# Polar step of a gated linear attention: one reciprocal per element in place of two, and other slots for its steps and for the norm's

## The edit

The polar step takes one reciprocal per element, of the product (mag0 + eps) * (mag0 + |re|), and gets both wanted reciprocals from it by multiplications; the correction of the square root goes over into both. `S1` and `S2` are new names for scratch in the first halves of QP and KP. The sign of `re` is moved into `im` by bit operations, ScalarE takes over the square of `re`, the absolute values and the rounding of the turns (a copy from PSUM with a bias), and the cosine is a sine of the absolute fraction with a bias of a right angle, in place of a half-angle sine and a square. `last` holds -1 in place of 1. Each step has its own slot. In the norm the sum moves a slot earlier on VectorE (3 to 2) and the squares one later on ScalarE (2 to 3), the mean's matmul goes from slot 5 to 4, the root from 6 to 5, the reciprocal from 7 to 6, and its correction from 8 to 10. TensorE's sums over time go from slots 20 and 22 to 19 and 21. Of VectorE's `polar` the diff shows below only what is there after, as additions; everything in `polar` and `polar_products` that is not shown is gone.

```diff
...
             def polar(u, slot):
+                def dve_done(step):
+                    act.wait_ge(pol_v, V_ALL * u + step)
                 if slot == 0:
                     act.wait_ge(a_in, 64 * u + 64)
-                    wait(act, pol_g, G_ALL * u)
+                    wait(act, rotated, G_ALL * u)
+                    nc.scalar.activation(T1[:], AR[:], ACT.Square).then_inc(pol_a, 1)
+                    act.wait_ge(a_in, 64 * u + 64)
+                    wait(act, rotated, G_ALL * u)
                     nc.scalar.activation(T2[:], AI[:], ACT.Square).then_inc(pol_a, 1)
-                if slot == 3:
-                    act.wait_ge(pol_v, V_ALL * u + V_POWER)
+                if slot == 1:
+                    act.wait_ge(a_in, 64 * u + 64)
+                    wait(act, phase_sum, TPU * u)
+                    nc.scalar.activation(T3[:], AR[:], ACT.Abs).then_inc(pol_a, 1)
+                if slot == 4:
+                    dve_done(V_POWER)
                     nc.scalar.activation(T2[:], T1[:], ACT.Sqrt).then_inc(pol_a, 1)
-                if slot == 17:
-                    act.wait_ge(pol_g, G_ALL * u + G_RATIO)
-                    nc.scalar.activation(T3[:], T3[:], ACT.Arctan, scale=2.0).then_inc(pol_a, 1)
+                if slot == 6:
+                    act.wait_ge(pol_a, A_ALL * u + A_SQRT)
+                    wait(act, tr_ready, n_tr(TPU * u - TPU) + 2)
+                    nc.scalar.activation(S2[:], T2[:], ACT.Square).then_inc(pol_a, 1)
+                if slot == 13:
+                    dve_done(V_CORR)
+                    nc.scalar.activation(S2[:], S2[:], ACT.Copy, scale=-EPS, bias=1.0).then_inc(pol_a, 1)
+                if slot == 18:
+                    dve_done(V_RATIO)
+                    nc.scalar.activation(T3[:], S1[:], ACT.Arctan).then_inc(pol_a, 1)
+                if slot == 19:
+                    dve_done(V_DECAY)
+                    act.wait_ge(phase_sum, TPU * u + 1)
+                    nc.scalar.activation(T2[:, 0, :], pW[:, 0, 0:HD], ACT.Copy, bias=ROUND).then_inc(pol_a, 1)
+                if slot == 22:
+                    dve_done(V_DECAY)
+                    act.wait_ge(phase_sum, TPU * u + 2)
+                    nc.scalar.activation(T2[:, 1, :], pW[:, 1, 0:HD], ACT.Copy, bias=ROUND).then_inc(pol_a, 1)
                 if slot == 23:
-                    act.wait_ge(pol_v, V_ALL * u + V_FRAC1)
-                    nc.scalar.activation(T2[:], FR[:], ACT.Sin, scale=2 * SIN_PI).then_inc(pol_a, 1)
-                    nc.scalar.activation(T1[:], FR[:], ACT.Sin, scale=SIN_PI).then_inc(pol_a, 1)
-                    act.wait_ge(pol_a, A_ALL * u + A_HALFSIN)
-                    nc.scalar.activation(T1[:], T1[:], ACT.Square).then_inc(pol_a, 1)
+                    dve_done(V_FRAC1)
+                    nc.scalar.activation(T2[:], FR[:], ACT.Sin, scale=-2 * SIN_PI).then_inc(pol_a, 1)
+                    dve_done(V_FRAC1)
+                    nc.scalar.activation(T1[:], FR[:], ACT.Abs).then_inc(pol_a, 1)
+                    act.wait_ge(pol_a, A_ALL * u + A_ABSFRAC)
+                    nc.scalar.activation(T1[:], T1[:], ACT.Sin, scale=-2 * SIN_PI, bias=right_angle[:]).then_inc(pol_a, 1)
...
-                if slot == 2:
+                if slot == 3:
...
-                if slot == 6:
+                if slot == 5:
...
+                def act_done(step):
+                    dve.wait_ge(pol_a, A_ALL * u + step)
                 if slot == 0:
+                    act_done(A_SQIM)
+                    act_done(A_SQRE)
+                    stt(AI.bitcast(i32), AR.bitcast(i32), SIGN, AI.bitcast(i32), ALU.bitwise_and, ALU.bitwise_xor).then_inc(pol_v, 1)
+                if slot == 1:
+                    act_done(A_SQIM)
                     stt(T1[:], T1[:], 2.0 ** -110, T2[:], ALU.max, ALU.add).then_inc(pol_v, 1)
+                if slot == 3:
+                    done(V_SIGN)
+                    act_done(A_ABS)
+                    ts(AR[:], AR.bitcast(i32), 0, 0.5, ALU.is_lt, ALU.mult).then_inc(pol_v, 1)
+                if slot == 4:
+                    act_done(A_SQRT)
+                    act_done(A_ABS)
+                    tt(T3[:], T3[:], T2[:], ALU.add).then_inc(pol_v, 1)
+                if slot == 5:
+                    done(V_DEN0)
+                    wait(dve, tr_ready, n_tr(TPU * u - TPU) + 1)
+                    stt(S1[:], T2[:], EPS, T3[:], ALU.add, ALU.mult).then_inc(pol_v, 1)
+                if slot == 7:
+                    done(V_PROD)
+                    nc.vector.reciprocal(S1[:, 1, :HD // 2], S1[:, 1, :HD // 2]).then_inc(pol_v, 1)
+                if slot == 8:
+                    done(V_PROD)
+                    nc.vector.reciprocal(S1[:, 0, HD // 2:], S1[:, 0, HD // 2:]).then_inc(pol_v, 1)
+                if slot == 9:
+                    done(V_PROD)
+                    nc.vector.reciprocal(S1[:, 0, :HD // 2], S1[:, 0, :HD // 2]).then_inc(pol_v, 1)
+                if slot == 10:
+                    act_done(A_SQROOT)
+                    tt(T1[:], T1[:], S2[:], ALU.subtract).then_inc(pol_v, 1)
                 if slot == 11:
+                    done(V_PROD)
+                    nc.vector.reciprocal(S1[:, 1, HD // 2:], S1[:, 1, HD // 2:]).then_inc(pol_v, 1)
+                if slot == 12:
+                    done(V_RECIP3)
+                    done(V_REST)
+                    tt(S2[:], S1[:], T3[:], ALU.mult).then_inc(pol_v, 1)
+                if slot == 13:
+                    done(V_RMEPS)
+                    stt(T1[:], T1[:], 0.5, S2[:], ALU.mult, ALU.mult).then_inc(pol_v, 1)
+                    done(V_RMEPS)
+                    stt(S1[:], T2[:], EPS, S1[:], ALU.add, ALU.mult).then_inc(pol_v, 1)
+                    done(V_RDEN0)
+                    done(V_CORR)
+                    tt(T2[:], T2[:], T1[:], ALU.add).then_inc(pol_v, 1)
+                if slot == 14:
+                    done(V_CORR)
+                    tt(T3[:], T3[:], T1[:], ALU.add).then_inc(pol_v, 1)
+                    done(V_MAG)
+                    done(V_DEN)
+                    stt(T1[:], T3[:], -1.0, S1[:], ALU.mult, ALU.mult).then_inc(pol_v, 1)
+                    done(V_ERR)
+                    stt(S1[:], T1[:], 2.0, S1[:], ALU.add, ALU.mult).then_inc(pol_v, 1)
+                if slot == 15:
+                    done(V_RDEN)
+                    tt(S1[:], S1[:], AI[:], ALU.mult).then_inc(pol_v, 1)
+                if slot == 17:
+                    dve.wait_ge(qk_in, 64 * u + 64)
+                    tt(QK, QL.rearrange("p t x -> p (t x)"), KL.rearrange("p t x -> p (t x)"), ALU.mult).then_inc(pol_v, 1)
                 if slot == 18:
+                    act_done(A_ATAN)
                     done(V_FLIP)
+                    stt(T3[:], T3[:], 1.0 / PI, AR[:], ALU.mult, ALU.add).then_inc(pol_v, 1)
                 if slot == 19:
+                    act_done(A_LOSS)
+                    done(V_MAG)
+                    wait(dve, decays_doubled, TPU * u)
+                    stt(Rw, T2[:], float(np.float32(0.999)), S2[:], ALU.min, ALU.mult).then_inc(pol_v, 1)
                 if slot == 20:
+                    act_done(A_TURN0)
+                    stt(FR[:, 0, :], T2[:, 0, :], ROUND, pW[:, 0, 0:HD], ALU.subtract, ALU.subtract).then_inc(pol_v, 1)
+                if slot == 22:
+                    act_done(A_TURN1)
+                    stt(FR[:, 1, :], T2[:, 1, :], ROUND, pW[:, 1, 0:HD], ALU.subtract, ALU.subtract).then_inc(pol_v, 1)
+                if slot == 23:
                     done(V_DECAY)
+                    done(V_QK)
+                    tt(QL[:], QL[:], Rw, ALU.mult).then_inc(pol_v, 1)
+                    act_done(A_COS)
+                    done(V_QDECAY)
+                    wait(dve, tr_ready, n_tr(TPU * u - TPU + 0) + 1)
+                    tt(QP[:, 0, :, 0:D], heads(QL)[:, 0], heads(T1)[:, 0], ALU.mult).then_inc(rotated, 1)
+                    act_done(A_SIN)
+                    done(V_QDECAY)
+                    wait(dve, tr_ready, n_tr(TPU * u - TPU + 0) + 1)
+                    tt(QP[:, 0, :, D:D2], heads(QL)[:, 0], heads(T2)[:, 0], ALU.mult).then_inc(rotated, 1)
...
+                if slot == 24:
...
                     nc.vector.tensor_reduce(DG[:], QK.rearrange("p (n d) -> p n d", d=D), mybir.AxisListType.X, ALU.add).then_inc(pol_v, 1)
...
             def normalise(u, slot):
-                if slot == 3:
+                if slot == 2:
                     dve.wait_ge(squares, u + 1)
                     tt(X1[:, 0, :], X1[:, 0, :], X1[:, 1, :], ALU.add).then_inc(summed, 1)
...
-                if slot == 7:
+                if slot == 6:
                     dve.wait_ge(root, u + 1)
                     nc.vector.reciprocal(R1, R1).then_inc(norm, 1)
...
-                if slot == 8:
+                if slot == 10:
                     dve.wait_ge(norm, NV * u + 2)
...
-            def polar(u, slot, attended):
-                if slot in (20, 22):
...
+            def polar(u, slot):
```

(137 more changed lines are left out.)

3 lines of the change are left out of this document (removed).

## The computation

```python
mag = np.sqrt(a_re * a_re + a_im * a_im)
scale = np.minimum(mag, 0.999) / (mag + 1e-06)
a_re_n, a_im_n = (a_re * scale, a_im * scale)
for t in range(S):
    ar, ai = (a_re_n[:, :, t, :, None], a_im_n[:, :, t, :, None])
    new_re = ar * S_re - ai * S_im
    new_im = ar * S_im + ai * S_re
    kv = np.einsum('bhd,bhe->bhde', k[:, :, t], v[:, :, t])
    S_re, S_im = (new_re + kv, new_im)
    y[:, :, t] = np.einsum('bhd,bhde->bhe', q[:, :, t], S_re)
# x = y as rows of 384
rms = np.sqrt(np.mean(x * x, axis=-1, keepdims=True) + 1e-06)
xn = x / rms * rms_g
g = xn @ w_gate
x = (g * (1.0 / (1.0 + np.exp(-g))) * (xn @ w_val)) @ w_out
h = np.maximum(np.maximum(x @ w1, x @ w2), x @ w3)
out = h @ w_out2
```

## Where the time went without the edit

| | |
|---|---|
| measured, median of 3 | 1412.63 us (1410.33 to 1415.99) |
| the profiled execution | 1412.22 us, its span 1410.4 us |
| TensorE matmuls busy | 1271.4 us (90%) |
| VectorE busy | 983.5 us (70%) |
| ScalarE busy | 547.0 us (39%) |
| GpSimd busy | 152.7 us (11%) |
| mean granted TensorE clock | 0.972 |

### Profiler output for the unedited kernel

One profiled execution on the slowest core, in us unless ns is written; L12 is line 12 of the kernel. 1 busy time (PEld: TensorE's weight loads), 2 busy tenths in 40 slices (PEclk: granted clock), 3 DMA queues, 4 the chain that ended last, 5 costly groups with the idle time before them and its releaser, 6 DMA issues. The chain is left out here.

```text
span 1410.4 us, 30892 instructions
## 1 busy us (share of the span) xinstructions
PE 1271.4 (90%) x13032; PEld 1154.6 (82%) x13032; DVE 983.5 (70%) x1426; ACT 547.0 (39%) x1010; POOL 152.7 (11%) x210
## 2 busy tenths in 40 slices
PE   0878889898889989888998989899999999999999
PEld 0777778888788888878888888889899788888888
DVE  7687987979889797888979798896545233223222
ACT  2353336444354644345464344544334222222121
POOL 0162411110111111011111001111000000000000
PEclk9999999999999999999999999999999999999999
DMA  3613012030121203012120301201211210110000
GB/s 67 209 44 74 7 25 52 18 74 7 35 52 41 52 18 74 7 35 52 40 53 19 69 12 35 52 18 30 74 63 35 68 45 0 46 45 20 26 23 23
DMA packets 158394, 61.37 MB, mean 44 GB/s; under 512 B 127280, under 2 KB 156336, under 8 KB 158256
## 3 DMA queue, kind: packets, MB, share of 16 engines
q1 hardware_dynamic: 154800, 54.67, 15.6%
q10 hardware_dynamic: 3456, 4.72, 0.9%
HBM read 45.22 MB, written 14.16 MB: 42 GB/s over the span
## 5 line engine op out<-in xcount | busy, mean ns | idle before, releaser
L827 PEld LDWEIGHTS psum<-QK_T 96*64 96x64 f32 x4608 | 149.6, 140 | 95.0 <-DVE QK_T L668 79.7
L827 PE MATMUL psum<-QK_T 96*64 96x32 f32 x4608 | 165.8, 226 | 63.5 <-DVE QK_T L668 62.1
L1077 PE MATMUL psum<-wg_hi,w_hi 128*128 128x512 f32 x648 | 200.9, 391 | 3.2 <-DVE wg_hi L1042 3.2
L1048 DVE TENSOR_TENSOR max<-max,psum 128x512 f32<-128x512 f32 x36 | 24.8, 688 | 176.3 <-ACT max L1011 176.3
L1077 PEld LDWEIGHTS psum<-wg_hi,w_hi 128*128 128x128 f32 x648 | 122.3, 189 | 28.5 <-DVE wg_hi L1042 3.4
L882 PE MATMUL psum<-x_hi,wv_hi 128*128 128x256 f32 x432 | 133.8, 310 | 0.0
L882 PE MATMUL psum<-x_hi,wg_hi 128*128 128x256 f32 x432 | 132.4, 307 | 0.3 <-DVE x_lo L720 0.2
L897 PE MATMUL psum<-h_hi,wo_hi 128*128 128x256 f32 x432 | 128.8, 298 | 1.8 <-DVE h_lo L730 1.7
L1077 PE MATMUL psum<-wg_hi,w_lo 128*128 128x512 f32 x324 | 126.6, 391 | 0.0
L897 PE MATMUL psum<-h_lo,wo_hi 128*128 128x256 f32 x432 | 125.0, 289 | 0.0
L897 PE MATMUL psum<-h_hi,wo_lo 128*128 128x256 f32 x432 | 124.7, 289 | 0.0
(11 more groups left out here) (131 smaller groups left out, 2964.6 us busy)
## 6 DMA issues: line engine op xcount, KB each, us to landing
work<-in_a_re SPq DMA_DIRECT2D x24, 192.0 KB, 3.2
work<-in_a_im SPq DMA_DIRECT2D x24, 192.0 KB, 3.7
work<-in_q SPq DMA_DIRECT2D x24, 192.0 KB, 3.9
work<-in_k SPq DMA_DIRECT2D x24, 192.0 KB, 3.8
work<-in_v SPq DMA_DIRECT2D x24, 192.0 KB, 3.9
y_dram<-Y SPq DMA_DIRECT2D x48, 96.0 KB, 2.0
X<-y_dram SPq DMA_DIRECT2D x12, 384.0 KB, 3.5
x_dram<-X SPq DMA_DIRECT2D x12, 384.0 KB, 2.5
```

Of the source, the lines that this page charges most:

```text
L827: m = mm(pL[cols, l % 2, h * HALF:(h + 1) * HALF].rearrange("p (n x) -> p n x", x=x), KT[:, h, cols], QT[:, h, cols].rearrange("p (n two x ...
L1048: tt(M[:, j % 2, :], M[:, j % 2, :], pH[:, 3 * (j % 2) + 1, :], ALU.max).then_inc(max_done, 1)
L1077: m = mm(pH[:, 3 * (j % 2) + b, :], w, x[:, c, :], start=(n == 0), stop=(n == 3 * KC - 1))
```

## On the chip

The kernel now needs 2.8% less time.

The changed kernel takes 1371.63 us, the median of four runs (1370.32 to 1376.3); the kernel before took 1412.58 us beside it. The ratio is 0.972, with a 95% interval of 0.9694 to 0.9746. The profiled execution took 1376.3 us, its span 1374.5 us.

The account below looks back on a forecast made before the run. TensorE and VectorE were taken to share the limit, with 83 us of TensorE's waits as ceiling. 35 us over 11 units and 4 us from the lone polar step gave 1412.6 - 39, about 1374 us, range 1350 to 1398.

Parts of the forecast that it names:

- full-width reciprocals: Polar step on VectorE: taking two out saves 61.3 us in the sum, and 64.1 us of them are kept.
- The failed step: Level slots: polar work falls from about 10 to 4 us in slots 17 to 22; about 3.2 us per unit gained.
- the term put at nothing: The norm's moved steps: no gain counted, only a risk of VectorE's sum in slot 2 against ScalarE's squares in slot 3.
- the ceiling: Interleaved units: TensorE's waits for VectorE's in-place product of a level, 83 us in all, limit the gain.
- The lone polar step: Unit 0, before the interleaved units: TensorE waits 35.2 us for it; 4 us gain forecast.
- tight hand-offs: Interleaved units: VectorE stalls just ahead of a level's product, some 4.5 us per unit; about 1425 us, chance of slower 0.04.

## Review

### Why the time came out as forecast, and why the reason given for it held only in part

The forecast was 1374 us, and 1371.6 us was measured. The number held; the step that was to carry it held only in part.

**The main cause is how much VectorE work stands in single gaps between two products, and not how much VectorE has to do in all.** TensorE's levels wait for a product that VectorE makes in place, and VectorE takes its steps in a fixed order. Before, several long steps stood between two products of neighbouring slots, and TensorE waited 83.2 us; after, it waited 43.7 us. The changed kernel with 89 us of useless passes added, so that VectorE was busy 977.6 us as it was before (983.5), still took 1381.8 us, 31 us less than before. Its eleven units, from the first level of the first unit to that of the twelfth, took 889.2 us in the profile, against 889.8 us without the passes and 922.4 us before the change. With only the norm's six steps put back into their old slots the changed kernel took 1399.4 us, so these slots are worth 28 us, and with only the four correction passes of the norm put back from slot 10 to slot 8 it took 1385.7 us, about 14 us for 1.6 us of work a unit. Taking load out of a gap without a wait gives nothing there: the old kernel without its two full-width reciprocals of slots 13 and 14, 50 us lighter on VectorE, took 1408.6 us, a ratio of 0.9992 (0.9972 to 1.0012).

**The failed step.** The prediction added up the polar passes of all level slots: about 10 us a unit would fall to 4 us in slots 17 to 22, and the first half would lose about 2 us. From this it took 3.2 us a unit less waiting of TensorE. It gave the norm's moves nothing, and counted them only as a risk. The waits fell by 3.5 us a unit, but in other places:

- In slots 4 to 10 they fell from 3.48 to 1.74 us. With the norm alone back in its old slots they were 3.85 us, with all the new polar arithmetic in place. So this half of the gain is the norm's slots, the term put at nothing.
- In slots 17 to 23 they fell from 3.25 to 1.44 us, and stayed at 1.45 us with the norm back. So this half is the polar step's, as forecast. But the sum of its passes is not what counts: with 3.7 us of passes a unit put back into slots 18 to 20 the waits were 1.46 us. With the new arithmetic near the old slots, and the norm in its old ones, they were 2.46 us, and with its decay, sums over time and first rounding moved to their new slots as well 1.58 us. So fewer passes and other slots both had a part.

VectorE's busy time fell by 82 us, where 103 us were forecast. The full-width reciprocals are 61 us of it as foreseen, so the other passes shrank by 21 us and not by 42. As the norm's share was left out and the load's share set too high, it is partly luck that the sum came within 3 us.

**What held.** The waits of TensorE for a level's product were the ceiling, and about half of them went (39.5 of 83.2 us). The lone polar step brought 4.9 us of wait less, and the first level started 3.8 us earlier; 4 were forecast. Here the lighter arithmetic itself pays: without the two full-width reciprocals alone this wait fell from 35.2 to 30.8 us. ScalarE took 48 us more, 60 had been allowed for. That was not quite free, as TensorE's transposes now wait 8.2 us for its copy into QK_T, against 0.4 us before.

**The rival, tight hand-offs.** It did not make the changed kernel slow, but it is real. VectorE there waits 15.0 us in all for ScalarE's square of the new unit, between two units, where four added passes a unit left the average unit as it was (79.46 us both times). The kernel before had such a hand-off: VectorE waited 27.0 us for TensorE's sum over time, written in the same slot, and the changed kernel waits 6.5 us at these steps. With the new arithmetic put near the old slots, and ScalarE's rounding between TensorE's sum and VectorE's fraction in one slot, VectorE waited 37.5 us for it, and the kernel took 1450.9 us, 38 us more than before with 78 us less on VectorE. With the sum, the decay and the first rounding one slot earlier it took 1421.8 us. What was left shows as a wait of 2.5 us a unit behind three passes crowded into slot 4 (0.8 us before); this was that run's own choice, and it wasn't tried apart.

**The clock.** It is no part of the gain: between 60 and 1050 us the granted clock stood at half for 71.7 us before and 64.9 us after, and busy time on TensorE is about the same (1271.4 and 1273.3 us). It is a large part of what bad slots cost. With the arithmetic near the old slots these stretches sum to 143.4 us, and TensorE needed 1311.6 us for the matmuls that took 1271.4 us before. The clock fell right behind a wait of 2.49 us there. The Trainium skill, "TensorE: Matmul & The Clock Gate", What's actually happening, says that the gate follows how busy TensorE has been; the trace agrees, as the rate falls behind waits, though not behind each one.

**What stays open.** The old arithmetic in the new slots wasn't tried, so it isn't shown that two reciprocals would have fitted; only VectorE's total was restored, not the same passes. Apart from the 4 us of the lone polar step, the share of the lighter load is not measured by itself: the 89 us of added passes cost about 10 us, with intervals that overlap (ratio 0.9787, 0.9732 to 0.9842, against 0.972, 0.9694 to 0.9746), but they stood where VectorE had time. Of the norm's 28 us, about 14 belong to the correction; the others weren't divided between the reciprocal and the earlier sum, mean and root. Why 0.7 us a unit more pass between two units wasn't isolated either. In a unit looked at, ScalarE's queue held two squares of the polar step, 0.83 us each, between its copies of the transposed q and k, where the kernel before had one, and TensorE waited 0.52 us there.

### What to carry to other kernels

Where two engines hand a buffer back and forth every few microseconds, look at each gap between two hand-offs by itself: what counts is the longest queue of other work in one gap against what the partner has to do in it, not the busy share. Work taken out of a gap that had slack is worth nothing, and 1.6 us moved out of a full gap was worth about 14 us over 12 units. A step that runs alone, as the first polar step here, is the exception: there the lighter arithmetic saved 4 us. Judge two sets of moves together as well as apart: the norm's new slots gained 28 us with the new polar steps and lost time with the old ones.

### What the runs showed of the hardware that was not expected

Waits of TensorE of 1.6 to 2.5 us could be followed by half clock (PEclk 0.50, matmuls of 256 columns at 0.41 us in place of 0.28), so that a late product costs more than its wait: in the slowest run TensorE's idle time was 141.3 us against 139.0 us before, and of the 42.5 us between the two spans 40 us were busy time. And 43 to 45 us of added VectorE work cost 5 us or nothing (the intervals overlap with those of the changed kernel) at both places where it was put, even in slots where levels run.
